# The up product of the second half: seven products of half matrices for two chunks at a time

**Profile.** How to read it: one execution, slowest core, us unless ns; L and a number is a source line. 1 busy time by engine, 2 the same in 40 slices (tenths; PEclk the granted TensorE clock), 3 DMA queues, 4 the chain that set the end, 5 groups by cost and what they waited for, 6 DMA issues and landing times.

```text
span 983.6 us, 18145 instructions
## 1 busy us (share of the span) xinstructions
PE 951.4 (97%) x6592; PEld 852.0 (87%) x6592; DVE 654.1 (66%) x1623; ACT 415.7 (42%) x985; POOL 503.3 (51%) x597
## 2 busy tenths in 40 slices
PE   6999979999999999999999999999999999999998
PEld 3555558888887878789999999999999999999998
DVE  6989999899989999714433333334857557546644
ACT  5667677666766675423423232323304113102110
POOL 4658888675767665405534343424626426316322
PEclk9999999999999999999999999999999999999999
DMA  8699896868686867577162222221400200201001
GB/s 267 195 264 313 258 293 180 260 174 244 180 262 171 247 180 212 152 218 282 63 253 97 98 97 97 98 93 53 158 1 10 89 1 19 80 1 37 13 1 49
DMA packets 54938, 141.57 MB, mean 144 GB/s; under 512 B 8513, under 2 KB 23873, under 8 KB 53057
## 3 DMA queue, kind: packets, MB, share of 16 engines
q1 hardware_dynamic: 43712, 107.97, 34.4%
q10 hardware_dynamic: 11136, 32.45, 11.7%
HBM read 72.23 MB, written 25.69 MB: 100 GB/s over the span
## 4 chain that ended last, share of the span: by engine, by line
PE 81%; DVE 9%; DMA 3%; SPq 2%; issue 2%; ACT 1%; ACTq 1%; POOL 0%
PE psum L926 18%; PE psum L828 14%; PE psum L884 12%; PE psum L869 12%; PE psum L938 10%; PE psum L790 8%; PE psum L771 5%; DVE nmx L1208 3%; DMA zbuf<-ybuf 2%; SPq L591 2%; DVE e_ring L1221 2%; DMA k_raw<-k 1%; DVE g_raw L1254 1%; DVE ybuf L1240 1%; DVE raw_a L1314 1%
## 5 line engine op out<-in xcount | busy, mean ns | idle before, releaser
L1432 POOL TENSOR_TENSOR g<-g_raw,g 128x288 fp32r<-128x288 f32 x160 | 132.5, 839 | 219.4 <-ACT g L1075 203.1
L1468 POOL TENSOR_SCALAR e_ring<-e_ring,rden,uni 128x576 f32<-128x576 f32 x144 | 118.6, 824 | 55.8 <-DVE rden L1232 50.0
L771 PE MATMUL psum<-ks,qs 128*128 128x288 f32 x640 | 125.7, 323 | 11.7 <-DVE qs L1197 7.9
L1032 ACT ACTIVATE e_ring<-psum,nmx 128x576 f32<-128x576 f32 x144 | 106.7, 741 | 67.1 <-DVE nmx L1208 64.2
L771 PEld LDWEIGHTS psum<-ks,qs 128*128 128x128 f32 x640 | 95.4, 190 | 36.8 <-issue 25.9
L1071 ACT ACTIVATE g_raw<-psum 128x288 f32<-128x288 f32 x128 | 52.6, 411 | 169.5 <-PE psum L869 158.6
L1208 DVE TENSOR_REDUCE nmx<-psum 128x1 f32<-128x576 f32 x144 | 108.7, 755 | 20.0 <-PE psum L771 19.4
L1254 DVE SCALAR_TENSOR_TENSOR g_raw<-g_raw,beta_sb,psum 128x288 f32<-128x288 f32 x128 | 65.1, 511 | 83.5 <-ACT g_raw L1071 82.7
L1221 DVE SCALAR_TENSOR_TENSOR e_ring<-psum,thr,e_ring 128x576 f32<-128x576 f32 x144 | 115.1, 799 | 4.5 <-ACT e_ring L1032 4.3
L1240 DVE STREAM_TRANSPOSE ybuf<-e_ring 128x576 f32<-128x576 f32 x144 | 110.7, 769 | 0.0
L884 PE MATMUL psum<-g,w_b 128*128 128x288 f32 x768 | 104.6, 295 | 3.9 <-POOL g L1432 3.9
(11 more groups left out here) (91 smaller groups left out, 1386.1 us busy)
## 6 DMA issues: line engine op xcount, KB each, us to landing
zbuf<-ybuf SPq DMA_DIRECT2D x96, 180.0 KB, 4.1
zbuf<-ybuf SPq DMA_DIRECT2D x96, 144.0 KB, 4.1
xy<-xs SPq DMA_DIRECT2D x12, 1152.0 KB, 5.3
raw_a<-weights SPq DMA_DIRECT2D x49, 256.0 KB, 5.8
k_raw<-k ACTq DMA_DIRECT2D x15, 576.0 KB, 7.6
q_raw<-q ACTq DMA_DIRECT2D x15, 576.0 KB, 4.5
xs<-x_hl SPq DMA_DIRECT2D x28, 288.0 KB, 5.5
zbuf<-ybuf ACTq DMA_DIRECT2D x32, 180.0 KB, 5.2
```

The source lines that it names most:

```text
L771: last = mm(dst, qs[:, par, at:at + P], ks[:, par, part, h, cols], start=(m == 0), stop=(m == 2 * len(terms) - 1))
L1432: sub = lambda out_, a, hi: nc.gpsimd.tensor_tensor(out_, a, hi.bitcast(F32), ALU.subtract)
L1468: nc.gpsimd.tensor_scalar(e, e, rden[:, i:i + 1], uni[:, i:i + 1], ALU.mult, ALU.add)\
```

**Timings so far.**

| what | value |
|---|---|
| median of 3 executions | 988.26 us (986.45 to 989.19) |
| the profiled execution: its time, its span | 985.43 us, 983.6 us |
| TensorE (PE) busy | 951.4 us, 97% of the span, 6592 matmuls |
| VectorE (DVE) busy | 654.1 us, 66% |
| GpSimd (POOL) busy | 503.3 us, 51% |
| ScalarE (ACT) busy | 415.7 us, 42% |
| granted TensorE clock | 9 tenths or more in all 40 slices |
| the chain of waits that ended last | PE 81%, DVE 9%, DMA 3% |

**Computes.**

```python
# x: 2304 x 512, the attention output
h = x @ w_in                                       # 2304 x 2048
g = np.maximum(h, 0.0) + alpha * np.minimum(h, 0.0)
x = (g @ w_out).astype(np.float32)                 # 2304 x 512
# second block
a = x @ w1                                         # 2304 x 1024
b = x @ w2
h = a * b @ w3
out = (h @ w_out2).astype(np.float32)
```

**Patch.** The second half now takes two chunks (a duo) at a time. The up product is cut into 2 x 2 blocks, with the weights' 512 inputs and 1024 features and the duo's two chunks as the sides. It is made with seven products of sums of blocks instead of eight products (`up_product`, 42 matmuls for each of 16 steps). VectorE makes the seven sums of each step out of PSUM (`up_sums_of`). Of a step's four tiles it applies the activation to three and GpSimd to one. The down product is made in two halves of a duo, each from two steps: eight accumulations of 12 matmuls, whose first six use the earlier step (`down_part`). VectorE adds each to the running result, 16 additions for each duo. The tokens' sums and their hi and lo parts are made for each duo, and the tokens are loaded as hi and lo and added again, by VectorE for the first duo and by GpSimd for the others. The last stage's weight groups 0 and 1 are made during the second half, groups 2 and 3 during the last stage's first duo.

```diff
+UP_M = FT // 2
+UP_HALF = SEVEN * UP_M // 2 + PARTS
+UP_TURNS = DUOS * 2 * UP_HALF
+UP_SUMS = 7
+C11, C22, C12, C21 = range(4)
+HELD_OF = [0, 3, 2, 1]
+FIRST_GROUPS = {(1, 0): [(0, 0), (0, 1)], (1, 1): [(0, 2), (0, 3)], (2, 0): [(0, 4), (0, 5), (0, 6)],
+                (2, 1): [(1, 0), (1, 1)], (3, 0): [(1, 2), (1, 3), (1, 4)], (3, 1): [(1, 5), (1, 6)]}
+LATE_HI = {0: [(2, k) for k in range(3)], 1: [(2, k) for k in range(3, 7)], 2: [(3, k) for k in range(3)],
+           3: [(3, k) for k in range(3, 7)]}
...
+            def load_up_group(j):
+                for kh in range(2):
+                    for c, x in enumerate(((A11, S1), (A12, A22))[kh]):
+                        sp.dma_start(up_of(j, x, True)[:, 1, :], weights[N_WP + N_M1 + 2 * (2 * kh + j) + c]).then_inc(s_u_in[j], 16)
+            def load_down_piece(f):
+                sp.dma_start(raw_d[:, 1, f, :], weights[N_WP + N_M1 + FT + f]).then_inc(s_d_in[f], 16)
...
             load_chunk(xs, INTER + 1, 1)
-            for slot in range(SLOTS):
-                load_b_piece(slot)
+            for j in range(2):
+                load_up_group(j)
+            for c in range(2):
+                sp.dma_start(x_first[:, c, :, :, :], xs[c]).then_inc(s_first_in, 16)
+            for f in range(FT):
+                load_down_piece(f)
             for c in range(2):
                 ck = INTER + c
-                sp.wait_ge(s_h, FT * (ck + 1))
-                load_chunk(xs, c, c)
                 sp.wait_ge(s_ye, KD * (ck + 1))
-                sp.dma_start(yp[ck], y_buf[:, :, :]).then_inc(s_yp_out, 16)
-            for q in range(GROUPS):
+                sp.dma_start(yp[ck], (y_buf if c else y_tail)[:, :, :]).then_inc(s_yp_out, 16)
+            def load_weight_groups(q):
                 for i, x in enumerate((A11, S1, A12, A22)):
                     sp.dma_start(weights_of(q, x, True)[:, 1, :], weights[N_WP + 2 * N_M1 + 4 * q + i]).then_inc(s_s_in[q], 16)
-            sp.wait_ge(s_yp_out, 16 * 2 + 16)
+            sp.wait_ge(s_yp_out, 16 * 2)
+            for m in range(Y_RAW):
+                sp.wait_ge(s_ya_out[m], Y_STORES * INTER)
...
+            for p in range(DUOS):
+                if p:
+                    sp.wait_ge(s_ys, 32 * p)
+                sp.dma_start(y_buf[:, :, :], yp[2 * p + 1]).then_inc(s_yp_in, 16)
+                sp.dma_start(spare[:, RAW:, :], yp[2 * p]).then_inc(s_yp_in, 16)
+                operands_made(p)
+                if p == 0:
+                    load_weight_groups(0)
+                    load_weight_groups(1)
+                if p + 1 < DUOS:
+                    for c in range(2):
+                        sp.dma_start(y_in[:, c, :, :], xs[2 * (p + 1) + c, :, 0, :, :]).then_inc(s_xh_in, 16)
+                    for i in range(4):
+                        c, kh = divmod(i, 2)
+                        if i:
+                            sp.wait_ge(s_xq, 2 + 4 * p + i)
+                        sp.dma_start(t3_raw[:, :, :], xs[2 * (p + 1) + c, :, 1, 2 * kh:2 * kh + 2, :]).then_inc(s_xq_in, 16)
+                else:
                     load_duo(0)
-                sp.wait_ge(s_ye, KD * (NCH + ck + 1))
-                sp.dma_start(ys[ck], y_buf[:, :, :]).then_inc(s_ys, 16)
+                    sp.wait_ge(s_up, SEVEN * UP_M * DUOS)
+                    load_weight_groups(2)
+                    load_weight_groups(3)
+                sp.wait_ge(s_dne, PARTS * (2 * p + 1) + KD)
+                sp.dma_start(ys[2 * p + 1], y_buf[:, :, :]).then_inc(s_ys, 16)
+                sp.wait_ge(s_dne, PARTS * (2 * p + 2))
+                sp.dma_start(ys[2 * p], spare[:, RAW:, :]).then_inc(s_ys, 16)
...
             for ck in range(INTER, NCH):
                 hidden(ck, w_a, SLOTS // 2, ck % 2, 16)
                 down_half(ck, w_a, 0)
-            split_pieces(N_M1 + FT)
-            for ck in range(NCH):
-                hidden(NCH + ck, w_b, 0, ck % 2, 16 * (ck // 2) + 32)
-                if ck == 0:
-                    split_pieces(2 * N_M1)
-                down_half(NCH + ck, w_b, SLOTS // 2)
-            def bank_free(turn):
-                half, i = divmod(turn - 8, HALF_DUO)
+            def up_bank_free(turn):
+                half, i = divmod(turn - 8, UP_HALF)
                 if turn < 8:
                     if turn >= 4:
-                        pe.wait_ge(s_ye, (2 * NCH - 1) * KD + (turn - 4) + 1)
+                        pe.wait_ge(s_ye, NCH * KD - KD + (turn - 4) + 1)
+                elif i >= SEVEN * UP_M // 2:
+                    pe.wait_ge(s_dne, PARTS * half + i - SEVEN * UP_M // 2 + 1)
+                elif i % SEVEN == A11:
+                    pe.wait_ge(s_up1, UP_M // 2 * half + i // SEVEN + 1)
+                else:
+                    pe.wait_ge(s_usum, UP_SUMS * (UP_M // 2 * half + i // SEVEN) + READ[i % SEVEN])
+            def up_product(at, k):
+                p, m = divmod(at, UP_M)
+                if m == 0:
+                    for by in range(2):
+                        pe.wait_ge(s_tl[by], seven_counts(p, k + 1)[by])
+                up_bank_free(up_turn(at, k))
+                for j in range(2):
+                    for wp, xp in ((0, 0), (0, 1), (1, 0)):
+                        last = mm(up_bank(at, k), up_of(j, k)[:, wp, m * P:(m + 1) * P],
+                                  tokens_of(k)[:, xp, j, :], start=(j + wp + xp == 0), stop=(j == 1 and wp == 1))
+                last.then_inc(s_up, 1)
+            def down_part(half, i, first):
+                n, c = PARTS * half + i, 1 - i // KD
+                if first:
+                    up_bank_free(down_turn(n))
+                at = 2 * half + (not first)
+                for b in range(2):
+                    x = ((C11, C12), (C21, C22))[b][c]
+                    f = at % UP_M + UP_M * b
+                    pe.wait_ge(s_ugl, UP_M * at + x + 1)
+                    for wp, gp in ((0, 0), (0, 1), (1, 0)):
+                        last = mm(down_bank(n), w_d[:, wp, f, i % KD * P:(i % KD + 1) * P], g[:, gp, up_g(at, x), :],
+                                  start=(first and b + wp + gp == 0), stop=(not first and b == 1 and wp == 1))
+                if not first:
+                    last.then_inc(s_dn, 1)
+            for by in range(2):
+                pe.wait_ge(s_ul[by], seven_counts(2, 0)[by])
+            for at in range(UP_M * DUOS):
+                for k in range(SEVEN):
+                    up_product(at, k)
+                if at % 2 == 1:
+                    if at == 1:
+                        for by in range(2):
+                            pe.wait_ge(s_dl[by], FT // 2)
+                    for first in (True, False):
+                        for i in range(PARTS):
+                            down_part(at // 2, i, first)
...
+            def token_operand_hi(P, k):
+                if P:
+                    act.wait_ge(*last_use(P, k))
+                act.wait_ge(*raw_tokens(P))
                 if k in (T1, T2, T3, T4):
-                    act.wait_ge(s_ts, 4 * p + {T3: 1, T1: 2, T2: 3, T4: 4}[k])
+                    act.wait_ge(s_ts, 4 * P + {T3: 1, T1: 2, T2: 3, T4: 4}[k])
                 copy(tokens_of(k)[:, 0, :, :], token_source(k)).then_inc(s_th, 1)
+            for c in range(2):
+                for f in range(FT):
+                    activations_of(INTER + c, f)
+                activation_hi(INTER + c, FT - 1)
+                if c == 0:
+                    for j in range(2):
+                        for x in range(SEVEN):
+                            up_operand_hi(j, x)
+            for x in range(SEVEN):
+                token_operand_hi(0, x)
+            for f in range(FT):
+                down_hi(f)
+            def first_up_product(at):
+                act.wait_ge(s_up, SEVEN * at + 1)
+                if at == 0:
+                    act.wait_ge(s_gl, NCH * FT)
+                if at >= 2:
+                    act.wait_ge(s_ugl, UP_M * (at - 1))
+                copy(held(at, 0), up_bank(at, A11)).then_inc(s_up1, 1)
+            def up_negative(at, c):
+                act.wait_ge(s_usum, UP_SUMS * at + {C11: 2, C22: 5, C12: 6, C21: 7}[c])
+                if c == C11 and at % 2 == 0 and at:
+                    act.wait_ge(s_dn, PARTS * (at // 2))
+                nc.scalar.activation(up_temp(at, c), up_held(at, c), ACT.Relu, scale=-1.0).then_inc(s_un, 1)
+            def up_hi(at, c):
+                act.wait_ge(s_ua[c == C12], at + 1 if c == C12 else 3 * at + {C11: 1, C22: 2, C21: 3}[c])
+                copy(g[:, 0, up_g(at, c), :], up_held(at, c)).then_inc(s_ugh, 1)
+            for p in range(DUOS):
+                for m in range(UP_M):
+                    at = UP_M * p + m
+                    first_up_product(at)
+                    if m % 2:
+                        up_hi(at - 1, C12)
+                        up_hi(at - 1, C21)
+                    up_negative(at, C11)
+                    up_negative(at, C22)
+                    up_hi(at, C11)
```

(210 more changed lines are left out.)

257 lines of the change are left out of this document (118 added, 139 removed).

**Forecast.** TensorE was taken to bound the second half. Terms -12.8 - 3.9 + 1 + 3 + 2 + 2.5 = -8.2 us gave 980 us from 988.26, range 973 to 989 us.

**Effect.** Change in run time: +3.9%.

The changed kernel takes 1026.47 us (median of four, 1023.96 to 1029.52), against 987.36 us before (four runs): 39.1 us more, a ratio of 1.039 with a 95% interval of 1.0359 to 1.042. They are the slowest execution of the changed kernel and the fastest of the kernel before, so they lie 44.0 us apart where the medians lie 39.1 us apart.

What follows compares the result with a forecast made beforehand.

Steps and rivals of the forecast that it cites:

- The up product goes from 768 to 672 matmuls: Second half's up product: 96 fewer matmuls at 133 ns, 12.8 us saved, all on TensorE's path.
- In the first duo alone GpSimd stands at the first quarter: Second half's first duo: weight groups load ahead of the next tokens, delaying GpSimd's lo parts for the second step; 2 us lost.
- The last stage's first duo loses 2.5 us: Last stage's first duo: weight sums and lo parts on VectorE make one step exceed 5.6 us; 2.5 us lost.
- VectorE and GpSimd both dense lengthen each other's work: Second half: the last lo part misses its cover in each of eight down halves by 1.5 us.
- the way to the other side: Strongest contrary case: dense engines slow each other, plus 8 us more at three places, 992 us; slower by over 0.3%: 0.09.
- the three places: Entry to the second half, its first duo, last stage's first duo: waits of 3, 2 and 2.5 us; contrary case 8 us more.
- The 3.9 us that TensorE used to wait for GpSimd mostly go: Second half: waits for GpSimd's last lo part, 3.9 us, mostly vanish, as six matmuls per down accumulation give 6.4 us cover.
- 1 us of steady waiting comes: Second half: VectorE and GpSimd nearly full during steps but recovering in down halves, so 1 us of steady waits in all.
- The entry into the second half costs 3 us: Start of second half: VectorE has token additions, sums, lo parts and four down lo parts before its first sums; 3 us lost.

**Why the prediction was wrong.**

The prediction was 980 us, 8 us faster, and the kernel became 39.1 us slower. **The main cause is the reload of the tokens in quarters.** For three of the four duos (a duo is two chunks of tokens) SyncE loads the tokens' lo part, what is left after rounding, in four pieces (quarters) through one buffer, and GpSimd adds each piece before the next may be loaded. With these loads and additions left out the kernel took 1000.98 us in place of 1026.47: 25.5 us of the 39.1. The second cause is the two weight groups moved into the last stage: with them left out as well it took 991.21 us, 9.8 us less. That is still 3.2 us above the kernel before, measured beside it. In that kernel's trace the second half was only 1.5 us shorter than before although 96 matmuls are gone, while chunks 6 and 7 ahead of it took 4.1 us more and the last stage 1.6 us more.

Point by point:

- *The up product goes from 768 to 672 matmuls, worth 12.8 us.* The counts were right: the whole kernel has 6496 against 6592. With both causes left out the second half takes 208.0 us against 209.5, with 11.3 us of waits in it.
- *In the first duo alone GpSimd stands at the first quarter, which costs 2 us.* This is the step that failed. I priced one wait at one place and took its cause to be the weight groups loaded ahead of it. It comes back in each of the three duos that load quarters: TensorE waits 4.97, 4.39 and 4.55 us for the lo parts that GpSimd makes behind that quarter, also where no weight groups are loaded. There SyncE had first waited for the earlier duo's result to be stored, and the quarter went out behind four loads of 576 KB. The third and fourth quarters add about 2.9 us of waiting and 1.4 us of addition each. That holds VectorE's token sums and through them the next step's sums (waits of 2.64 us in one duo and of 0.66 and 3.09 us in the next on TensorE). I read each engine's work as a sum over a step, and not what stands in its program behind a load. With the additions kept and the loads left out the kernel took 1014.89 us, so the loads in series are worth 11.6 us and the additions at their place, the first of which then waited for another load, 13.9 us. With only the first addition moved behind the second step it took 1023.88 us, as VectorE then stood 8.07 us.
- *No term for the clock.* The sum priced every wait by its length alone. In the kernel before the granted clock is 1.00 in this stretch. Behind each wait of over 4 us in the changed kernel's second half it fell, to 0.83 as a mean of the window from 520 to 540 us, and 48 matmuls took 8.2 to 9.1 us in place of 6.6 us. Without the quarters the clock stayed at 1.00 from 520 to 700 us. Of the 25.5 us, 18.0 were waits and about 7 this clock. The Trainium skill, page "Trainium Architecture — The Big Picture", section "What this means for kernel authors", says that TensorE runs at 1.2 or 2.4 GHz depending on recent activity, and these rows agree.
- *The last stage's first duo loses 2.5 us to the weight work put there.* Right place, wrong size: the last stage took 13.3 us more (297.9 against 284.6 us), and leaving the two groups out shortened it by 10.5 us. That took 8.1 us off the kernel's time with the quarters in place and 9.8 us without them. Between its sums of the second and of the third step VectorE spends 8.1 us on four weight sums and two lo parts of 128x512, which take 0.68 us each at best and up to 1.7 us while GpSimd makes its own lo parts. TensorE then waits 4.24 us for VectorE and 2.77 us for GpSimd, and runs slower behind both. I had counted 1.06 us for each of four sums and a loss of 2.5 us in all.
- *VectorE and GpSimd both dense lengthen each other's work.* I gave this as the way to the other side, with 992 us. That figure takes the 8 us at the three places as their total; on top of the 7.5 us already in the sum it would have been about 1000 us. The effect is real: in the second duo a weight sum of VectorE takes 1.92 us beside GpSimd's addition of 1.81 us, against 0.69 and 1.42 us when alone. The Trainium skill, page "SBUF — State Buffer", section "SBUF: two separate sides", says that the two share a pair of ports, held by one of them for a whole instruction, so that the other blocks. The rows agree. No run here took this cost away by itself.
- *The 3.9 us that TensorE used to wait for GpSimd mostly go, and 1 us of steady waiting comes.* Without the quarters TensorE waits 0.50 to 0.98 us in six of the seven down halves behind the first, 4.0 us in all. That is four times my figure, and as much as the 3.9 us that I had counted as won.
- *The entry into the second half costs 3 us.* It costs more. The four lo parts of the down weights that I had seen take VectorE 6.8 us ahead of its first sums, and TensorE waits 2.40 and then 1.87 us. A part lies earlier than I looked: 2.47 us of waiting in chunk 7 of the first half, where VectorE's six lo parts of the new up weights take 10.3 us in one piece ahead of the activations. Chunks 6 and 7 take 4.3 us more than before.
- *No term for the boundary between the second half and the last stage.* There TensorE waits 3.06 us for one lo part that stands behind eight additions in VectorE's program. With that lo part put ahead of them the wait was gone.

**What to carry to other kernels.**

When a change puts a load in front of an engine's work, write down for each engine what stands behind that load in its program, and what stands ahead of the load in the program that issues it. The price is not the engine's share of the step but the time of the whole chain of load, addition and next load through one buffer, less the cover that the waiting engine has, paid in every turn of the loop. Moving the instruction that waits can only hand the wait to the engine that stands next in the chain, as the 1023.88 us of the moved addition show. Add the clock: in the changed kernel's second half TensorE lost 1.6 to 2.5 us more behind each pause of 4.4 to 5.0 us, and 1.2 us behind one of 2.40 us. A shorter pause is not sure to be followed by it: behind 2.47 us in chunk 7 48 matmuls took 8.18 us in the changed kernel and 6.66 us in the one with the moved addition.

**What the runs showed of the hardware.**

- A load of 288 KB into the one buffer took 2.8 us from issue to landing (median of twelve), and up to 8.7 us. In the second duo the first quarter, issued behind four loads of 576 KB, was 7.0 us on its way. GpSimd's idle time in front of each third and fourth quarter was 2.8 to 3.5 us. The Trainium skill, page "DMA: Bandwidth & Descriptors", section "Anatomy of one DMA — SWDGE (gpsimd) path", gives for transfers that GpSimd issues about 2.0 us of fixed cost plus the bytes at 436 GB/s. By that an estimate for a load of this size is 2.7 us if GpSimd issues it. SyncE issues it here, and no run compares the two.
- VectorE's tensor_tensor of 128x512 float32 in SBUF took 0.68 us alone and 1.3 to 1.9 us beside GpSimd, while its additions out of PSUM of 128x288 kept their 0.45 us.
- A wait that the profile puts down to "issue" can be a wait for a semaphore: the one of 3.04 us at the start of the last stage went away when VectorE's lo part was made earlier.
